# Three triangular-solve stages as block-diagonal products on the full TensorE array

## The edit

The inverse blocks are placed on the diagonal of a 128x128 matrix a pair, so each Z stage makes one product a pair over the full array in place of two on 64x64 quarters. In the host's arrays of keys and values the two 32-token halves of a chunk are swapped, so that the rows and columns used by cross_z and end_z are 0 to 95 (WIDE) of the output. The products of keys are no longer interleaved with the pairs of cross_z and end_z but made after start_z, ahead of y_and_state; ScalarE's and VectorE's copies of them move with them.

```diff
-    ROWS = H2 + D
+    ROWS, WIDE = H2 + D, H2 + BL
...
-        cross = late.take(8 * PAIRS * H2).rearrange("p (g q i) -> p g q i", g=8, q=PAIRS)
+        cross = late.take(8 * PAIRS * WIDE).rearrange("p (g q i) -> p g q i", g=8, q=PAIRS)
...
-        inv_diag = common.take(8 * PAIRS * H2).rearrange("p (g q i) -> p g q i", g=8, q=PAIRS)
+        inv_diag = common.take(8 * PAIRS * P).rearrange("p (g q i) -> p g q i", g=8, q=PAIRS)
...
-            def start_z(n):
+            def start_z(n, new):
...
                 for p in range(PAIRS):
-                    for e in range(2):
-                        own = rows_of(e)
-                        mm = pe.matmul(ps_z[n % 2][own, p, :], inv_diag[own, n % 8, p, :], group(n)[own, p, 0:D2],
-                                       start=(p == 0), stop=False, skip_group_check=True)
+                    mm = pe.matmul(ps_z[n % 2][:, p, :], inv_diag[:, n % 8, p, :], group(n)[:, p, 0:D2],
+                                   start=(p == 0), stop=False, skip_group_check=True)
                 mm.then_inc(z_open, 1)
-
-            def cross_z(n, g):
+                for g in new:
+                    products_ready(g)
+                    for p in range(PAIRS):
+                        products(g, p)
+
+            def cross_z(n):
...
-                if g is not None:
-                    products_ready(g)
                 for p in range(PAIRS):
-                    for e in range(2):
-                        own = rows_of(e)
-                        mm = pe.matmul(ps_c[own, p, :], cross[own, n % 8, p, :], z_first[own, p, :], start=True, stop=True)
-                    if p == PAIRS - 1:
-                        mm.then_inc(cross_done, 1)
-                    if g is not None:
-                        products(g, p)
-
-            def end_z(n, g):
+                    mm = pe.matmul(ps_c[0:WIDE, p, :], cross[:, n % 8, p, :], z_first[:, p, :], start=True, stop=True)
+                mm.then_inc(cross_done, 1)
+
+            def end_z(n):
...
                 pe.wait_ge(cross_ready, n + 1)
-                if g is not None:
-                    products_ready(g)
                 for p in range(PAIRS):
-                    for e in range(2):
-                        own = rows_of(e)
-                        mm = pe.matmul(ps_z[n % 2][own, p, :], inv_diag[own, n % 8, p, :], z_cross[own, p, :],
-                                       start=False, stop=(p == PAIRS - 1), skip_group_check=True)
-                    if p == PAIRS - 1:
-                        mm.then_inc(z_done, 1)
-                    if g is not None:
-                        products(g, p)
+                    mm = pe.matmul(ps_z[n % 2][0:WIDE, p, :], inv_diag[0:WIDE, n % 8, p, 0:WIDE], z_cross[0:WIDE, p, :],
+                                   start=False, stop=(p == PAIRS - 1), skip_group_check=True)
+                mm.then_inc(z_done, 1)
...
-                act.activation(z_cross[:, :, :], ps_c, ACT.Copy).then_inc(cross_ready, 1)
+                act.activation(z_cross[0:WIDE, :, :], ps_c[0:WIDE], ACT.Copy).then_inc(cross_ready, 1)
...
-                former = end_group(n - 1) if n > 0 else None
-                if former is not None:
-                    take_n(former, range(2))
+                new = [g for g in products_of(n) if g in ACT_N]
                 if n < GROUPS:
                     take_z_first(n)
-                if former is not None:
-                    take_n(former, range(2, PAIRS))
-                if n in X_SPLITS:
-                    ff.split_x_hi(act, X_SPLITS.index(n), 0)
+                for g in new:
+                    take_n(g, range(2))
                 if n >= 2:
                     take_y(n - 2)
                     take_state(n - 2)
+                if n in X_SPLITS:
+                    ff.split_x_hi(act, X_SPLITS.index(n), 0)
                 if n < GROUPS:
                     take_cross(n)
+                for g in new:
+                    take_n(g, range(2, PAIRS))
...
             for n in range(LAST_MM):
-                if n > 0 and end_group(n - 1) is not None:
-                    take_products(end_group(n - 1))
...
                 if 1 <= n <= GROUPS:
                     effective_q(n - 1)
+                if end_group(n) is not None:
+                    take_products(end_group(n))
                 if n < GROUPS:
                     scale_z(n)
```

More of the change, by code:

```diff
@@ L84, in end_group, with products_of @@
         return n + LEAD if n < GROUPS - LEAD else None
+    def products_of(n):
+        return tuple(g for g in (mid_group(n), end_group(n)) if g is not None)
     DVE_N = tuple(range(FIRST)) + tuple(mid_group(n) for n in range(TWICE[0], TWICE[1] + 1))
@@ L196, in build_attention @@
         x_rows = x_out.rearrange("(p r) n -> r p n", p=PAIRS)
-        ZERO_CONST, LIMIT_CONST, CROSS_CONST, CONSTS = 1, 4, 10, 13
+        ZERO_CONST, LIMIT_CONST, CROSS_CONST, CONSTS = 1, 4, 12, 15
         def ring(h):
@@ L211, in rows_of, with first_half @@
             return slice(H2 * head, H2 * head + count)
+        def first_half(head):
+            return slice(H2 * head + BL, H2 * head + H2)
         def keys_of(h):
@@ L235, in place @@
         def place(groups, s):
-            at, cols, first, past = slice(BL * s, BL * s + BL), block_cols(s), groups[0], groups[-1] + 1
-            dst = inv_diag[at, first:past, :, cols].rearrange("j g p i -> j (g p) i")
+            at, first, past = slice(BL * s, BL * s + BL), groups[0], groups[-1] + 1
+            dst = inv_diag[at, first:past, :, at].rearrange("j g p i -> j (g p) i")
             return dst, turned()[at, PAIRS * first:PAIRS * past, :]
@@ L300, in store_n @@
                     dst = cross_dram[4 * h:4 * h + 4, :, e].rearrange("g p j i -> j (g p) i")
-                    sp.dma_start(dst, n_all[rows_of(e, BL), half, :, BL:C]).then_inc(n_stored[half], 16)
+                    sp.dma_start(dst, n_all[first_half(e), half, :, 0:BL]).then_inc(n_stored[half], 16)
             def load_blocks(r):
@@ L328, in move_cross @@
                 for e in range(2):
-                    rows = rows_of(e, BL)
-                    sp.dma_start(cross[rows, 4 * h:4 * h + 4, :, BL:C],
-                                 n_all[rows, h, :, BL:C].rearrange("j (g p) i -> j g p i", g=4)
+                    rows = first_half(e)
+                    sp.dma_start(cross[rows, 4 * h:4 * h + 4, :, H2 * e:H2 * e + BL],
+                                 n_all[rows, h, :, 0:BL].rearrange("j (g p) i -> j g p i", g=4)
                                  ).then_inc(cross_moved[h], 16)
@@ L338, in load_cross @@
                 for e in range(2):
-                    sp.dma_start(cross[rows_of(e, BL), four, :, BL:C],
+                    sp.dma_start(cross[first_half(e), four, :, H2 * e:H2 * e + BL],
                                  cross_dram[4 * h:4 * h + 4, :, e].rearrange("g p j i -> j g p i")
@@ L349, in load_inverse @@
                 for s in range(SUB):
-                    sp.dma_start(inv_diag[BL * s:BL * s + BL, four, :, block_cols(s)],
+                    sp.dma_start(inv_diag[BL * s:BL * s + BL, four, :, BL * s:BL * s + BL],
                                  inverse_dram[h // 2, g0:g0 + 4, :, s].rearrange("g p j i -> j g p i")
@@ L458, in _ @@
             pool.memset(limits[:, 1:2], 1e-6).then_inc(const_ready, 1)
-            for e in range(2):
[L460 to L463, removed]
+            for s in range(SUB):
+                at = slice(BL * s, BL * s + BL)
+                pool.wait_ge(const_ready, 4 + s)
+                pool.affine_select(out=before[at, :], in_=before[at, :], compare_op=ALU.is_gt, fill=0.0,
+                                   base=-BL if s % 2 == 0 else 0, pattern=[[1, C]],
+                                   channel_multiplier=-1).then_inc(const_ready, 1)
+            pool.wait_ge(const_ready, 8)
             pool.memset(ident[:, :], 0.0).then_inc(const_ready, 1)
-            pool.wait_ge(const_ready, 7)
+            pool.wait_ge(const_ready, 9)
             pool.affine_select(out=ident[:, :], in_=ident[:, :], compare_op=ALU.not_equal, fill=1.0, base=0,
                                pattern=[[-1, P]], channel_multiplier=1).then_inc(const_ready, 1)
-            pool.wait_ge(const_ready, 8)
+            pool.wait_ge(const_ready, 10)
             eye = iq[:, :, :, 0:D].rearrange("r a p d -> r (a p) d")
@@ L472, in _ @@
                                own[:, 1:2, 0:D].to_broadcast([ROWS, 8 * PAIRS, D]), ALU.add).then_inc(const_ready, 1)
-            pool.wait_ge(const_ready, 9)
+            pool.wait_ge(const_ready, 11)
             pool.memset(cross[:, :, :, :], 0.0).then_inc(const_ready, 1)
@@ L647, in _ @@
                 if n < GROUPS:
-                    start_z(n)
+                    start_z(n, products_of(n))
                 if n == 0:
@@ L655, in _ @@
                 if n < GROUPS:
-                    cross_z(n, mid_group(n))
+                    cross_z(n)
                 if n == 0:
@@ L661, in _ @@
```

(15 more changed lines are left out.)

## The program it belongs to

```python
def _attn_ref(q, k, v, beta) -> np.ndarray:
    B, H, S, D = q.shape
    k_n = k / (np.linalg.norm(k, axis=-1, keepdims=True) + 1e-06)
    state = np.zeros((B, H, D, D), dtype=np.float32)
    y = np.zeros_like(q)
    for t in range(S):
        kt, vt, bt = (k_n[:, :, t], v[:, :, t], beta[:, :, t, None])
        y[:, :, t] = np.einsum('bhd,bhde->bhe', q[:, :, t], state)
        v_old = np.einsum('bhde,bhd->bhe', state, kt)
        state = state + bt[:, :, :, None] * np.einsum('bhd,bhe->bhde', kt, vt - v_old)
    return y.astype(np.float32)

def reference(**kwargs):
    ...
    x = _moe_ref(x=x, **moe_kwargs)        # x @ w_in, a rational function, @ w_out
    return _moe2_ref(x=x, **moe2_kwargs)   # x @ w_in, squared relu, @ w_out
```

## Baseline

| what | value |
|---|---|
| median of 3 runs | 1103.68 us (1100.88 to 1104.02) |
| profiled execution | 1104.39 us, span 1102.7 us |
| granted TensorE clock, mean | 0.977 |
| TensorE matmul busy | 1029.9 us, 93% |
| VectorE, ScalarE, GpSimd busy | 664.5, 594.0, 465.3 us |
| the chain that ended last | PE 82%, issue 4%, POOL 4%, DVE 3%, DMA 3% |

### One profiled run, no edit

How to read it: one execution, slowest core, us unless ns; L and a number is a source line. 1 busy time by engine, 2 the same in 40 slices (tenths; PEclk the granted TensorE clock), 3 DMA queues, 4 the chain that set the end, 5 groups by cost and what they waited for, 6 DMA issues and landing times.

```text
span 1102.7 us, 25705 instructions
## 1 busy us (share of the span) xinstructions
PE 1029.9 (93%) x10186; PEld 869.4 (79%) x10186; DVE 664.5 (60%) x1124; ACT 594.0 (54%) x1160; POOL 465.3 (42%) x737
## 2 busy tenths in 40 slices
PE   9677677788889999999999999999999999999998
PEld 7376676688878888888888888888888888888887
DVE  5985586234459988797878879854343433333332
ACT  3653444334569787777877788653333323333322
POOL 4284804783059887778777878300000000000000
PEclk9898889899999999999999999999999999999999
DMA  9978787567522010100101011140101001010000
GB/s 215 203 159 172 161 184 157 116 139 196 127 66 72 15 58 1 58 1 1 59 1 58 1 58 59 42 129 1 58 1 32 26 1 58 1 58 1 3 28 29
DMA packets 177816, 77.27 MB, mean 70 GB/s; under 512 B 139456, under 2 KB 165184, under 8 KB 176576
## 3 DMA queue, kind: packets, MB, share of 16 engines
q1 hardware_dynamic: 167712, 70.90, 25.9%
q10 hardware_dynamic: 9984, 4.72, 1.7%
HBM read 54.63 MB, written 20.71 MB: 68 GB/s over the span
## 4 chain that ended last, share of the span: by engine, by line
PE 82%; issue 4%; POOL 4%; DVE 3%; DMA 3%; SPq 2%; ACT 1%; ACTq 0%; POOLq 0%; DVEq 0%
PE ps L1178 11%; PE ps L1180 11%; PE ps L1179 11%; PE ps L1164 11%; PE ps L1166 11%; PE ps L1165 11%; PE ps L588 3%; PE ps L553 2%; PE ps L539 2%; PE ps L567 2%; POOL shared L452 2%; POOL scan_x L445 1%; PE ps L608 1%; PE ps L493 1%; PE ps L618 1%
## 5 line engine op out<-in xcount | busy, mean ns | idle before, releaser
L1164 PE MATMUL ps<-x_split,weights 128*128 128x512 f32 x576 | 224.9, 390 | 2.7 <-DVE g_lo L1325 2.2
L1178 PE MATMUL ps<-g_hi,weights 128*128 128x512 f32 x576 | 224.2, 389 | 0.1
L1165 PE MATMUL ps<-x_split,weights 128*128 128x512 f32 x576 | 224.1, 389 | 0.0
L1166 PE MATMUL ps<-x_split,weights 128*128 128x512 f32 x576 | 224.1, 389 | 0.0
L1180 PE MATMUL ps<-g_hi,weights 128*128 128x512 f32 x576 | 224.1, 389 | 0.0
L1179 PE MATMUL ps<-g_lo,weights 128*128 128x512 f32 x576 | 224.1, 389 | 0.0
L1335 DVE TENSOR_TENSOR common<-common 128x512 f32<-128x512 f32 x96 | 66.3, 691 | 135.4 <-ACT common L1237 133.8
L1243 ACT ACTIVATE g_hi<-common 128x512 fp32r<-128x512 f32 x96 | 60.7, 633 | 142.1 <-PE ps L1180 137.6
L1164 PEld LDWEIGHTS ps<-x_split,weights 128*128 128x128 f32 x576 | 108.1, 188 | 26.4 <-DVE g_lo L1325 3.3
L1406 POOL TENSOR_TENSOR common<-common,g_hi 128x512 f32<-128x512 f32 x96 | 124.5, 1297 | 9.0 <-DVE g_hi L1313 9.0
L1399 POOL TENSOR_TENSOR common<-common 128x512 f32<-128x512 f32 x96 | 124.3, 1295 | 8.2 <-POOL common L1392 0.2
(11 more groups left out here) (117 smaller groups left out, 1917.3 us busy)
## 6 DMA issues: line engine op xcount, KB each, us to landing
scan_late<-kq_in SPq DMA_DIRECT2D x10, 896.0 KB, 7.3
shared<-w_in SPq DMA_DIRECT2D x32, 192.0 KB, 2.6
shared<-w_out SPq DMA_DIRECT2D x32, 192.0 KB, 3.2
scan_late<-q_in SPq DMA_DIRECT2D x12, 448.0 KB, 4.8
x_first<-y_t ACTq DMA_DIRECT2D x48, 96.0 KB, 3.5
shared<-x_first SPq DMA_DIRECT2D x6, 768.0 KB, 5.9
x_second<-shared SPq DMA_DIRECT2D x6, 768.0 KB, 4.2
shared<-x_second SPq DMA_DIRECT2D x6, 768.0 KB, 5.9
```

The source lines that it names most:

```text
L1164: pe.matmul(bank(n), lo, x_hi[:, slot, k, :], start=(k == 0), stop=False)
L1165: pe.matmul(bank(n), hi, x_lo[:, slot, k, :], start=False, stop=False)
L1166: mm = pe.matmul(bank(n), hi, x_hi[:, slot, k, :], start=False, stop=(k == KT - 1))
L1178: pe.matmul(ps_y[m], lo, g_hi[:, d, :], start=(f == 0), stop=False)
```

## Timing with the edit

| | before | after |
|---|---|---|
| median, 5 runs each | 1103.68 us | 1109.56 us (1108.63 to 1113.32) |
| span of the profiled execution | 1102.7 us | 1107.8 us |
| TensorE matmul busy | 1029.9 us, 93% | 1074.0 us, 97% |
| TensorE matmul records | 10186 | 9034 |
| instruction queue of TensorE (q8) | 81 packets, 1.33 MB | 71 packets, 1.16 MB |

What follows compares the result with a forecast made beforehand. The prediction took TensorE as busiest in the 48 scan steps, also held by the inversion of the blocks, its transfer and apparent instruction fetching. 12 + 8 - 10 - 3 = +7 us gave 1110 us, range 1092 to 1124.

Steps and rivals of the forecast that it cites:

- the full array: Z stages of the scan: about 0.80 us each and not 0.68, +0.36 us a step, +12 us in all.
- the moved products: Products of keys in the scan run alone, about 0.87 us a group; in some twelve later steps, +8 us.
- a smaller instruction stream: TensorE's gaps in the scan shrink with 17 to 19% fewer instructions; 40% of roughly 25 us, -10 us.
- an earlier N: Blocks of N leave earlier in their step, -3 us before the stall at 121 to 133 us.
- as predicted for group 8: First eight scan steps: the wait for the inverse absorbs the cost of products run alone.
- The way to the other side: Scan: full-array products at 0.08 us a record, gaps nearly vanish; -15 us, 1089 us; chance of faster 0.29.

## Looking back

### Why the prediction was right, and which of its terms were not

The prediction was 1110 us, slower with a chance of 0.55, and 1109.56 us was measured. The direction and the total came out right, the total by luck: its four terms were 12 us for the full array, 8 us for the moved products, 10 us back from a smaller instruction stream and 3 us back from an earlier N. The first and the third were both too small and about cancel, the second did not show in the time, and the fourth had the wrong sign. That last one made the measured loss.

**The full array costs more than foreseen.** A Z stage was put at 0.80 us for 0.68 us, 0.36 us a step. In steps 27 to 46 TensorE was busy for 79.0 us before and for 90.6 us after, 0.58 us more a step; like for like, step 46 went from 3.84 us to 4.57 us. Two things add to it. In series of their own, a product with 128x128 fp32 weights costs 0.110 us a record at 96 moving columns and 0.109 us at 48, so there the weights set the pace, and two quarters side by side 0.086 us. And every passage between full array and quarters cost 0.16 us in such series; a step has four. The prediction had the first in part and the second not at all. Together these prices of series come to an estimated 0.95 us a step: 4 x 0.16 for the passages, 8 x (0.110 - 0.086) for the first stage, and some 0.06 us for each of the other two at the 0.093 us a record of 96x96 weights. That is more than the step really grew by, so part of them is hidden there and the split between the two is not measured. The Trainium skill bears on both. "TensorEngine Tiling (Array Packing)", section "Key Properties", says that a change of tiling mode drains TensorE; the 0.16 us agree. "TensorE: Matmul & The Clock Gate", section "LDWEIGHTS (loading the stationary operand)", gives the time of a weight load as the number of its columns over 1.2, in ns; by that page 128 columns are an estimated 107 ns, against 110 measured, and the load of 96 columns, an estimated 80 ns, would fall below the 93 ns a record that were measured with 96x96 weights.

**The smaller instruction stream gives back more.** The prediction took 10 us back out of 25. Idle time of TensorE in the scan for which the profile shows no reason was 34.2 us before and none after. That these are fetches of instructions is inferred from counts in the kernel before; a run with more instructions in each late step, meant to test it, settled nothing. Its busy time between the ends and starts of such gaps (stretch, length, busy and records by engine):

```profile
210.54:218.49 7.95, 7.93 (x252) 7.40 (x251) 3.22 (x5) 2.94 (x8) 4.95 (x13) 1.00 0.78 153
220.22:228.17 7.95, 7.95 (x252) 7.49 (x252) 2.36 (x4) 2.94 (x8) 5.95 (x45) 1.00 0.68 161
277.94:281.89 3.95, 3.94 (x126) 3.75 (x126) 1.61 (x3) 1.58 (x4) 0.00 (x0) 1.00 1.01 192
283.30:302.94 19.64, 19.47 (x630) 18.67 (x629) 9.69 (x15) 11.55 (x25) 0.00 (x0) 1.00 0.40 115
```

The stretches hold 126, 252 or 630 matmuls and about as many weight loads, 1, 2 or 5 times 252 records, which with a few waits between them, not counted here, would be 256 instructions; the queue moved 1.33 MB in 81 packets, about 16 KB each, or 256 times 64 bytes. But the smaller stream is not all of it. With the products moved and Z still on quarters, so with as many instructions as before, the gaps were 16.6 us, and 18.3 us when ScalarE also took all of N late in its step; with the full array and N late they were 1.7 us. So about half of the 34.2 us went with the move, and why is open. From step 24 to step 46 the two terms cancel against the kernel before (100.7 us before, 99.7 us after). Against the kernel on quarters with the products moved and N late they do not quite: from step 26 to step 46 that one took 88.2 us, and the changed kernel 90.6 us.

**The moved products, put at 8 us, cost nothing in the total.** With the products and copies moved and Z on quarters the kernel took 1100.59 us, ratio 1.0009 [0.9994, 1.0023]. The price of a group by itself was sized about right, 1.02 us (55.91 to 56.93 us) for the 0.87 us predicted; in the profiled execution fewer gaps (16.6 us for 34.2) and a shorter wait for the inverses (1.1 us for 10.0) made up for it.

**The transfers of the inverses absorb the early loss, as predicted for group 8.** The lag was 7.2 us at step 7 and 1.3 us at step 8, and again 14.7 and 5.5 us at steps 23 and 24. TensorE waited 10.0 us for the inverses before and not at all after.

**The term with the wrong sign is ScalarE's order, and it is the main cause of the measured loss.** The prediction expected 3 us back from N leaving earlier in its step. Instead ScalarE, which now takes the first half of N before it takes y, stands still where a new chunk's scales are not ready, and TensorE behind it. ScalarE's timeline in the kernel after:

```profile
139.81 0.52 ACT L716 ACTIVATE shared<-ps,scan_common 128x64 f32<-128x64 f32 x2 [4.86 <-issue]
140.22 0.38 ACT L738 ACTIVATE y_t<-ps 112x256 f32<-112x256 f32 x1
```

and VectorE's:

```profile
137.71 0.32 DVE L899 TENSOR_TENSOR shared<-shared,scan_x 128x150 f32<-128x150 f32 x1
...
139.55 0.17 DVE L845 TENSOR_TENSOR scan_common<-scan_x 128x16 f32<-128x16 f32 x1
```

L716 is the copy of N; it starts when VectorE, done with its steps of an inversion (L899), has written the scales (L845, 139.55 + 0.17 us). TensorE's waits in the kernel after, 50 to 315 us:

```profile
PE ps L586 <- ACT y_t L738: 13.2, 6, 4.3
```

After the two longest of ScalarE's waits TensorE also ran at half its clock for a step: steps 15 and 23 took 9.55 and 9.44 us where their neighbours took 5.18.

With the full array kept and ScalarE taking all of N after its copy of cross_z's result, the kernel took 1101.05 us, ratio 1.0006 [0.9988, 1.0023] in place of 1.0067. Moving only VectorE's part of the scales a little earlier did not help (1111.41 us, ratio 1.0078 [1.0058, 1.0098]): ScalarE still waited 16.8 us for them, against 18.1 us. The same early order of N with Z on quarters cost nothing (1100.59 us, ratio 1.0009 [0.9994, 1.0023]) although TensorE then waited 18.1 us for y: there, in the profiled executions, the wait for the inverses shrank to about 1 us from 12.7 us, its size on quarters with N taken late. Once the products are moved, the full array and ScalarE's early order are each harmless alone, as long as there is slack before the inverses; the full array uses the slack up, and then ScalarE's wait is paid. That it is paid through this slack is read from the waits, and no run removed the transfers themselves.

**The clock was in no term.** From 50 to 197 us the mean granted clock of TensorE was 0.88 of full speed before, 0.94 after, and 0.97 with the full array and N taken late. The kernel on the full array idles less in this stretch and loses less time at half clock, which may also pay for part of its longer stages. These are single executions, and no run separates this gain.

**The way to the other side** that the prediction named was that gaps nearly vanish and that full-array products stream at 0.08 us a record. The first did happen, the second did not: with 128x128 weights it was 0.110 us.

### What to carry to other kernels

Count passages between the full array and quarters before trading two quarter products for one full one: at 96 moving columns the full product took 0.110 us a record against 0.086 us for the two quarters, and the full array with the products of keys still interleaved took 3% more than the kernel before. Fewer instructions may be worth something by themselves: here gaps came in steps that worked through some 250 of them in about 4 us, and nearly none in steps with 208 in 4.57 us. When products are moved forward, look at what the copy of their result waits for on its engine and at what stands behind that copy in the queue.

### What the runs showed of the hardware

Half the clock after idle time. The stretches of the kernel after around the wait for y at step 14, with the granted clock as the number before the last two:

```profile
128.00:133.00 5.00, 5.00 (x94) 4.60 (x90) 1.83 (x7) 1.93 (x7) 4.37 (x9) 1.00 1.06 248
134.90:140.70 5.80, 1.52 (x24) 1.30 (x24) 4.42 (x17) 0.94 (x6) 3.33 (x38) 0.92 0.23 92
140.70:142.50 1.80, 1.75 (x33) 1.51 (x33) 0.00 (x0) 0.89 (x4) 0.00 (x0) 0.50 0.61 97
142.50:146.00 3.50, 3.50 (x21) 3.33 (x22) 2.78 (x8) 0.22 (x1) 0.00 (x0) 0.50 1.02 243
146.00:150.00 4.00, 4.00 (x72) 3.91 (x68) 1.07 (x3) 1.40 (x5) 0.00 (x0) 0.50 0.92 147
```

TensorE was granted 2.4 GHz while busy, and 1.2 GHz from 140.7 to 150 us after it had stood mostly idle for 5.8 us, so a wait of ScalarE cost more than its own length: a Z stage in that stretch (142.51 us in the chain) took 1.52 us for 0.85 us.
